# Two gated networks on one core: the products read their moving operand from the last token to the first

## The edit

Every matmul of the two networks now gets its moving operand with a step of -1 along the tokens: `x[..., ::-1]` where it is an input of a first product, and `part_columns(c)`, the 512 columns of chunk `c` from the last to the first, where it is a part of `g_hi` or `g_lo`. The outputs are written in order. So the columns of `h_ps`, `hidden`, `g_hi` and `g_lo` stand for the tokens from the last to the first, and those of `acc_a` and `acc_b` for the tokens in order. The convolution's matmuls and all work of the other engines are the same.

```diff
--- before.py
+++ after.py
@@ -775,6 +775,9 @@
             def columns(g, c):
                 return slice((g * CPG + c) * P, (g * CPG + c + 1) * P)
 
+            def part_columns(c):
+                return slice((c + 1) * TOK - 1, c * TOK - 1 if c else None, -1)
+
             def bank(g, c):
                 return h_ps[g % 2][:, c * TOK:(c + 1) * TOK]
 
@@ -782,14 +785,14 @@
 
                 w = (win_hi_a, win_lo_a, win_hi_a)[term][m]
                 x = (in_hi_a, in_hi_a, in_lo_a)[term][src]
-                return nc.tensor.matmul(bank(g, c), w[HALVES[r], columns(g, c)], x[HALVES[r], :],
+                return nc.tensor.matmul(bank(g, c), w[HALVES[r], columns(g, c)], x[HALVES[r], ::-1],
                                         start=start, stop=c == 0 and r == 1 and term == 2)
 
             def in_rest(m, g, src, term, r, start=False, stop=False):
 
                 w = (win_hi_b, win_lo_b, win_hi_b)[term][m]
                 x = (in_hi_b, in_hi_b, in_lo_b)[term][src]
-                return nc.tensor.matmul(bank(g, r), w[HALVES[r], columns(g, r)], x[HALVES[r], :],
+                return nc.tensor.matmul(bank(g, r), w[HALVES[r], columns(g, r)], x[HALVES[r], ::-1],
                                         start=start, stop=stop)
 
             def out_a_part(m, g, acc, c, term, r):
@@ -797,7 +800,7 @@
                 w = (wout_hi_a, wout_lo_a, wout_hi_a)[term][m]
                 x = (g_hi, g_hi, g_lo)[term]
                 return nc.tensor.matmul(acc_a[acc][:, :], w[HALVES[r], g * CPG + c, :],
-                                        x[g % PARTS][HALVES[r], c * TOK:(c + 1) * TOK],
+                                        x[g % PARTS][HALVES[r], part_columns(c)],
                                         start=g == 0 and c == 0 and term == 0 and r == 1,
                                         stop=g == GROUPS - 1 and c == 1 and term == 2 and r == 0)
 
@@ -817,7 +820,7 @@
                         split(pe, g // 2, 0)
                     if n == 2 and g == 0:
                         pe.wait_ge(in1_ready, 2)
-                    mm = nc.tensor.matmul(bank(g, c), w[0][:, columns(g, c)], x[1][:, :],
+                    mm = nc.tensor.matmul(bank(g, c), w[0][:, columns(g, c)], x[1][:, ::-1],
                                           start=start and n == 0, stop=stop and n == 2)
                 return mm
 
@@ -850,14 +853,14 @@
                 pe.wait_ge(hi_ready, base + g + 1)
                 for c in range(CPG):
                     f = g * CPG + c
-                    x = g_hi[g % PARTS][:, c * TOK:(c + 1) * TOK]
+                    x = g_hi[g % PARTS][:, part_columns(c)]
                     nc.tensor.matmul(acc_a[acc][:, :], wout_hi_a[m][:, f, :], x, start=False, stop=False)
                     nc.tensor.matmul(acc_a[acc][:, :], wout_lo_a[m][:, f, :], x, start=False, stop=False)
                     nc.tensor.matmul(acc_b[acc][:, :], wout_b[m][:, f, :], x, start=False, stop=False)
                 pe.wait_ge(lo_ready, base + g + 1)
                 for c in range(CPG):
                     f = g * CPG + c
-                    x = g_lo[g % PARTS][:, c * TOK:(c + 1) * TOK]
+                    x = g_lo[g % PARTS][:, part_columns(c)]
                     nc.tensor.matmul(acc_a[acc][:, :], wout_hi_a[m][:, f, :], x, start=False, stop=False)
                     mm = nc.tensor.matmul(acc_b[acc][0:DB, :], wout_b[m][:, f, 0:DB], x, start=False, stop=False)
                 mm.then_inc(parts_used, 1)
@@ -865,20 +868,20 @@
             def last_product(m, base, g, acc):
 
                 pe.wait_ge(hi_ready, base + g + 1)
-                nc.tensor.matmul(acc_a[acc][:, :], wout_hi_a[m][:, g * CPG, :], g_hi[g % PARTS][:, 0:TOK],
+                nc.tensor.matmul(acc_a[acc][:, :], wout_hi_a[m][:, g * CPG, :], g_hi[g % PARTS][:, part_columns(0)],
                                  start=False, stop=False)
                 pe.wait_ge(hi_ready, base + g + 2)
                 pe.wait_ge(lo_ready, base + g + 2)
                 for x, n in ((g_lo, DB), (g_hi, 2 * DB)):
                     for c in range(CPG):
                         mm = nc.tensor.matmul(acc_b[acc][0:n, :], wout_b[m][:, g * CPG + c, 0:n],
-                                              x[g % PARTS][:, c * TOK:(c + 1) * TOK], start=False,
+                                              x[g % PARTS][:, part_columns(c)], start=False,
                                               stop=x is g_hi and c == 1)
                 mm.then_inc(last_b, 1)
                 for w, x in ((wout_hi_a, g_hi), (wout_lo_a, g_hi), (wout_hi_a, g_lo)):
                     for c in range(1 if w is wout_hi_a and x is g_hi else 0, CPG):
                         mm = nc.tensor.matmul(acc_a[acc][:, :], w[m][:, g * CPG + c, :],
-                                              x[g % PARTS][:, c * TOK:(c + 1) * TOK], start=False,
+                                              x[g % PARTS][:, part_columns(c)], start=False,
                                               stop=x is g_lo and c == 1)
                 mm.then_inc(parts_used, 1)
```

## The program it belongs to

```python
def reference(x, weight, moe_w_in, moe_w_out, moe2_w_in, moe2_w_out):
    x = conv(x, softmax(weight)).reshape(8192, 192)      # 7 taps, causal, per head
    h = x @ moe_w_in                                     # 192 -> 2048
    x = (h * np.clip(h + 3.0, 0.0, 6.0) / 6.0) @ moe_w_out
    h = x @ moe2_w_in
    g = np.where(h > 0.0, h, np.exp(np.minimum(h, 0.0)) - 1.0)
    return (g @ moe2_w_out).astype(np.float32)
```

## Where the time went without the edit

| | before |
|---|---|
| median of 3 runs | 1138.06 us (1137.05 to 1138.13) |
| profiled execution | 1137.75 us, its span 1135.9 us |
| TensorE matmul busy | 1130.8 us, 100%, 9732 instructions |
| TensorE weight load busy | 1054.0 us, 93% |
| VectorE busy | 901.4 us, 79% |
| ScalarE busy | 632.6 us, 56% |
| chain that ended last | TensorE 100% |
| granted TensorE clock | 1.00 |

### One profiled run, no edit

One profiled execution on the slowest core, in us unless ns is written; L12 is line 12 of the kernel. 1 busy time (PEld: TensorE's weight loads), 2 busy tenths in 40 slices (PEclk: granted clock), 3 DMA queues, 4 the chain that ended last, 5 costly groups with the idle time before them and its releaser, 6 DMA issues.

```text
span 1135.9 us, 24067 instructions
## 1 busy us (share of the span) xinstructions
PE 1130.8 (100%) x9732; PEld 1054.0 (93%) x9732; DVE 901.4 (79%) x966; ACT 632.6 (56%) x688; POOL 40.4 (4%) x39
## 2 busy tenths in 40 slices
PE   9999999999999999999999999999999999999998
PEld 8999999998999999999999889899898998989987
DVE  8797877878778787887878878788787887876766
ACT  7765655555555555555555555455555655546544
POOL 5332000000000000000000000000000000000000
PEclk9999999999999999999999999999999999999999
DMA  5310010100101001010010100001000010000000
GB/s 178 106 54 1 1 34 0 33 0 0 33 0 33 0 0 33 0 33 0 0 33 0 33 0 9 24 0 33 0 28 5 0 33 0 13 1 10 6 2 28
DMA packets 10665, 22.48 MB, mean 20 GB/s; under 512 B 1425, under 2 KB 1425, under 8 KB 10641
## 3 DMA queue, kind: packets, MB, share of 16 engines
q1 hardware_dynamic: 10496, 22.12, 6.1%
q10 hardware_dynamic: 144, 0.01, 0.0%
HBM read 15.83 MB, written 6.29 MB: 19 GB/s over the span
## 4 chain that ended last, share of the span: by engine, by line
PE 100%; ACT 0%; DVE 0%; issue 0%
PE acc_a L799 31%; PE h_ps L785 30%; PE acc_b L807 21%; PE h_ps L792 15%; PE h_ps L820 0%; PE h_ps L961 0%; PE h_ps L971 0%; PE acc_a L961 0%; PE acc_a L880 0%; PE acc_a L854 0%; PE acc_b L862 0%; PE acc_b L856 0%; PE acc_a L855 0%; PE acc_a L861 0%; PE acc_b L874 0%; ACT early L509 0%
## 5 line engine op out<-in xcount | busy, mean ns | idle before, releaser
L390 ACT CAST g_hi<-hidden 128x1024 fp32r<-128x1024 f32 x254 | 267.0, 1051 | 350.5 <-DVE hidden L621 237.5
L642 DVE TENSOR_TENSOR g_lo<-hidden,g_hi 128x1024 fp32r<-128x1024 f32 x254 | 310.8, 1224 | 126.3 <-ACT g_hi L390 126.3
L799 PE MATMUL acc_a<-g_hi,wout_hi_a 64*128 64x512 f32 x1012 | 395.3, 391 | 0.0
L785 PE MATMUL h_ps<-in_lo_a,win_hi_a 64*128 64x512 f32 x1012 | 394.7, 390 | 0.0
L785 PE MATMUL h_ps<-in_hi_a,win_lo_a 64*128 64x512 f32 x1012 | 393.5, 389 | 0.0
L799 PE MATMUL acc_a<-g_hi,wout_lo_a 64*128 64x512 f32 x1012 | 393.4, 389 | 0.0
L785 PE MATMUL h_ps<-in_hi_a,win_hi_a 64*128 64x512 f32 x1012 | 393.3, 389 | 0.0
L807 PE MATMUL acc_b<-g_hi,wout_b 64*128 64x512 f32 x1012 | 354.1, 390 | 0.0
L807 PE MATMUL acc_b<-g_lo,wout_b 64*128 64x512 f32 x1012 | 314.0, 390 | 0.0
L799 PE MATMUL acc_a<-g_lo,wout_hi_a 64*128 64x512 f32 x1012 | 313.4, 389 | 0.0
L616 DVE SCALAR_TENSOR_TENSOR hidden<-hidden,h_ps 128x1024 f32<-128x1024 f32 x126 | 153.8, 1221 | 66.4 <-ACT hidden L380 66.3
(11 more groups left out here) (119 smaller groups left out, 1217.7 us busy)
## 6 DMA issues: line engine op xcount, KB each, us to landing
xwin_a<-x_win SPq DMA_DIRECT2D x16, 259.0 KB, 2.7
raw_in<-w_in SPq DMA_DIRECT2D x8, 512.0 KB, 3.7
out_t<-early SPq DMA_DIRECT2D x16, 256.0 KB, 3.0
xwin_b<-x_win SPq DMA_DIRECT2D x15, 259.0 KB, 3.0
raw_out<-w_out SPq DMA_DIRECT2D x8, 384.0 KB, 3.5
out_t<-early SPq DMA_DIRECT2D x16, 128.0 KB, 2.3
xnext_b<-x_win SPq DMA_DIRECT2D x1, 259.0 KB, 5.6
taps<-tap_w ACTq DMA_DIRECT2D x1, 7.0 KB, 1.9
```

Of the source, the lines that this page charges most:

```text
L390: nc.scalar.copy(g_hi[g % PARTS][:, :], hidden[:, g % 2, :]).then_inc(hi_ready, 1)
L642: nc.vector.tensor_tensor(g_lo[g % PARTS][:, :], hidden[:, g % 2, :], g_hi[g % PARTS][:, :].bitcast(F32), ALU.subtract).then_inc(lo_ready, 1)
L785: return nc.tensor.matmul(bank(g, c), w[HALVES[r], columns(g, c)], x[HALVES[r], :], start=start, stop=c == 0 and r == 1 and term == 2)
L799: return nc.tensor.matmul(acc_a[acc][:, :], w[HALVES[r], g * CPG + c, :], x[g % PARTS][HALVES[r], c * TOK:(c + 1) * TOK], start=g == 0 and ...
```

## On the chip

Run time went up by 1.5%.

| | before | after |
|---|---|---|
| median | 1137.61 us (1137.05 to 1138.13, 4 runs) | 1154.39 us (1153.58 to 1154.90, 4 runs) |
| ratio | | 1.0147, 95% interval 1.0129 to 1.0164 |
| profiled execution, its span | 1137.75 us, 1135.9 us | 1153.58 us, 1151.8 us |
| TensorE matmul busy | 1130.8 us | 1146.6 us |
| VectorE, ScalarE busy | 901.4, 632.6 us | 902.6, 632.0 us |

What follows compares the result with a forecast made beforehand. TensorE was taken to bound the kernel: about 9,730 matmuls times 115.1 ns, 1120 us, with start and end as before giving 1138 us, plus nothing for the turned read. Predicted 1139 us, range 1131 to 1163 us.

Steps and rivals of the forecast that it cites:

- no measurable change: Whole kernel: time within 0.2% of before, chance 0.50; likeliest value 1139 us.
- the rival: TensorE's matmul steps: turned stream costs at start or between columns, 0.24 instead of 0.23 us, near 1187 us; slower: 0.35.
- TensorE bounds the kernel: Wherever the change acts: TensorE busy throughout both long windows, 115.1 ns per matmul, its only wait 1.2 us at the start.
- the change adds no instruction and lets no engine start sooner: All engines: no instruction, byte, wait or buffer added or removed; buffers handed over whole by the same semaphores.
- the term for the read itself: Matmuls' moving-operand read: cost or gain taken as none, since the step between columns stays one element, only its sign turning.
- half of that, 1162 us: TensorE's matmul steps: half of the rival's added cost of 4,865 times 0.01 us, ending at 1162 us.
- the steps vary by some ns, and a turned stream meets other traffic at other places: TensorE's steps, 0.22 to 0.24 us: perhaps SBUF traffic, small, either sign; 1 ns on each of some 4,865 is 4.9 us.

## Looking back

### Why the prediction was half right

The prediction named 1139 us as likeliest, called no measurable change the likeliest case with 0.50, and gave a range of 1131 to 1163 us and 0.35 to slower. The kernel took 1154.4 us, 16.8 us more than before: inside the range, and on the side of the rival. That it lay inside is partly luck: the price of the turn came to 16.8 us only because the gaps of this layout had slowed the forward kernel already. Without the gaps the same turn cost 32.2 us, and 1138 us with that added would be 1170 us, outside.

**The main cause.** With the products' streams at a multiple of 256 bytes from the weights, one half of the array starts a matmul of 512 float32r columns every 226.7 ns when it reads forward and every 233.3 ns when it reads from the last column to the first. With the gaps left out of the layout the forward kernel took 1119.0 us and the turned one 1151.2 us: 32.2 us, or 6.6 ns on each of the 4865 steps (a step is the time from one start to the next on the same half of the array). In the layout of this change the forward kernel had already given back over half of that, 18.9 us: its gaps raised the mean forward step to 230.4 ns, and the turned one stands at 233.8 ns. The measured 16.8 us are the difference of these two, 3.44 ns times 4865 = 16.7 us.

**Right: TensorE bounds the kernel, and nothing but its own step can move it.** The prediction said that TensorE is busy throughout and waits only 1.2 us, at the start. Its wait on others stayed at 1.2 us and VectorE's busy time went from 901.4 to 902.6 us. All of the difference lies in the steps of TensorE: 4108 matmuls in 480 us instead of 4171.

**Right: the change adds no instruction and lets no engine start sooner.** The other engines only wait longer for TensorE, ScalarE 103.4 us at one line instead of 92.6.

**Wrong: the term for the read itself, which the prediction took as nothing because the distance between neighbouring columns stays one element.** This is the step that failed: the reading order alone cost 3.44 ns a step, 16.8 us. The order of the columns inside 256 bytes has a price. Read in blocks of 64 columns from the last to the first, each forward, the kernel without gaps took 1119.4 us, nothing more; with blocks of 16 columns 1151.7 us, all of the turn's price, though no column was read with a step of -1. The Trainium skill, "SBUF — State Buffer", section "Door 1: The DMA port swizzle", puts the price of an access pattern at crossings between 16-byte lines. By that rule a turned stream, which takes four columns from each line like a forward one, would cost nothing, and the measured 233.3 against 226.7 ns differs; what the runs show has a period of 256 bytes.

**The rival had the direction and not the size.** The prediction's rival, that a turned stream costs a little at its start or between its columns, let every step take the 0.24 us of the slower ones, 1187 us, and named half of that, 1162 us, for a smaller cost. The steps rose to 0.234 us. A timeline printed to 0.01 us can't tell 0.230 from 0.234 us in neighbouring rows; the count of matmuls in a long window can, 4171 against 4108 in 480 us.

**Half seen: the steps vary by some ns, and a turned stream meets other traffic at other places.** The prediction thought of reads that meet other traffic in SBUF. The steps do vary, but not by what other engines do: without gaps, and with the same VectorE and ScalarE work, every step in the kernel's cycle of 608 matmuls stands at 226.7 ns. What sets a forward step is mostly its distance from the weights modulo 256 bytes; whether the weights in use or those loaded next count wasn't told apart. Gaps made multiples of 256 bytes gave 1119.1 us; the gaps as they were cost the forward kernel 18.9 us and the turned one 3.2 us (1154.4 against 1151.2). Turning does make the time nearly indifferent to placement, at a price above what the placement of this layout costs. The Trainium skill, "TensorE: Matmul & The Clock Gate", section "Step-by-step: what each phase is for", says that the streaming operand and the weights have read ports of their own and that loading the next weights takes no read bandwidth from the running matmul. Forward steps of 226.7 to 236.7 ns at different offsets, measured with TensorE alone at work, show that where the two lie still matters.

**What stays open.** Which part of the chip sets the period of 256 bytes wasn't found. It is not the amount of weights read, since with 16 weight columns instead of 128 a turned step still took 233.3 ns. It isn't the two halves of the array working at once, since one half alone gave 226.9 and 233.3 ns. Why 384 columns pay 4.1 ns for the turn, 320 none, and 256 gain 1.7 ns, isn't explained; nor is the one offset, 16 bytes below a multiple of 256, that took 236.6 ns in one run and 233.3 ns in another. A stream with no weight load beside it wasn't tried.

### What to carry to other kernels

Where TensorE is busy all the time with matmuls of 512 columns, place every moving operand of float32r at a multiple of 256 bytes from the weights, and check it by the count of matmuls in a long window: here that took the kernel from 1137.9 to 1119.0 us by leaving the gaps out, the fastest version of this study, and to 1119.1 us by making them multiples of 256 bytes. For narrower streams measure first: with 256 columns and TensorE alone, an offset of 32 bytes took 117.8 ns a step, less than the 120.0 ns at a multiple of 256 bytes. Read the moving operand forward inside each 256 bytes; blocks of 64 columns can come from the last to the first for nothing. Before calling steps noisy, average them by their place in the kernel's cycle: if a place repeats within a nanosecond, the cause is fixed and can be removed.

### What was not expected of the hardware

- The step of a 512-column float32r matmul placed at a multiple of 256 bytes from its weights is 226.7 ns forward, 233.3 ns turned and 266.7 ns when turned inside blocks of 16 columns. From 256 to 512 columns the forward step grows from 120.0 to 226.7 ns, 0.417 ns for each column, which is one clock at 2.4 GHz. By that 512 columns last 213.3 ns, and the three steps are 13.3, 20.0 and 53.3 ns more, or 32, 48 and 128 clocks. With TensorE alone, no series of 96 such matmuls averaged less than 226.7 ns; in the kernel with the gaps single places of the cycle stood as low as 224.2 ns.
- The traffic of the other engines left no mark on TensorE's steps in the layout without gaps: 226.7 ns with VectorE 81% and ScalarE 57% busy, and 226.7 ns with TensorE alone.
- Costs of direction and placement don't add: 18.9 us for the gaps and 32.2 us for the turn, each alone, came to 35.4 us together.
